# One ring of score buffers over all attention tiles, log1p as a series on VectorE, router logits in four column groups, three slots for Q and K

**Profile.** How to read it: one execution, slowest core, us unless ns; L and a number is a source line. 1 busy time by engine, 2 the same in 40 slices (tenths; PEclk the granted TensorE clock), 3 DMA queues, 4 the chain that set the end, 5 groups by cost and what they waited for, 6 DMA issues and landing times.

```text
span 1419.6 us, 25240 instructions
## 1 busy us (share of the span) xinstructions
PE 1324.9 (93%) x7952; PEld 1124.3 (79%) x7953; DVE 917.1 (65%) x2159; ACT 491.2 (35%) x940; POOL 419.4 (30%) x368
## 2 busy tenths in 40 slices
PE   6999999989982899999999999994989999999999
PEld 5888778778761788888888888883889999989897
DVE  5877787777864688888887787773443434343432
ACT  4666666656651111122112211111122222223222
POOL 5443363363332404152441523502611010101000
PEclk9999999999995899999999999997999999999999
DMA  6544365355323427455475554713512020102000
GB/s 175 150 133 118 113 184 162 94 173 157 99 95 134 158 73 238 164 204 184 141 247 191 175 192 146 255 57 101 175 43 66 0 66 0 66 0 66 0 23 23
DMA packets 67531, 171.89 MB, mean 121 GB/s; under 512 B 9232, under 2 KB 13456, under 8 KB 67472
## 3 DMA queue, kind: packets, MB, share of 16 engines
q0 software_dynamic: 25792, 79.70, 17.6%
q1 hardware_dynamic: 27856, 66.23, 14.4%
q10 hardware_dynamic: 13824, 25.17, 5.2%
HBM read 143.51 MB, written 27.53 MB: 120 GB/s over the span
## 4 chain that ended last, share of the span: by engine, by line
PE 87%; DVE 4%; DMA 3%; POOL 2%; issue 2%; ACT 1%; ACTq 1%; POOLq 0%; DVEq 0%; SPq 0%
PE ps L1038 6%; PE ps L1115 6%; PE ps L1117 6%; PE ps L1116 6%; PE ps L1126 6%; PE ps L1128 6%; PE ps L1053 6%; PE ps L1127 6%; PE ps L1184 4%; PE ps L1166 4%; PE ps L1182 4%; PE ps L1167 4%; PE ps L1183 4%; PE ps L1168 4%; PE ps L1029 3%; PE ps L1030 3%
## 5 line engine op out<-in xcount | busy, mean ns | idle before, releaser
L879 DVE STREAM_TRANSPOSE ps<-ps 32x256 f32<-32x256 f32 x688 | 320.3, 466 | 74.4 <-PE ps L1117 64.8
L371 POOL TENSOR_TENSOR w_lo<-w_raw,w_hi 128x1024 fp32r<-128x1024 f32 x80 | 192.2, 2409 | 178.3 <-DMA w_hi<-chunks 115.8
L741 DVE TENSOR_REDUCE row_max<-ps 128x1 f32<-128x576 f32 x160 | 120.6, 754 | 86.0 <-PE ps L1030 83.5
L1126 PE MATMUL ps<-w_hi,ht_hi 128*128 x344 | 140.9, 410 | 4.4 <-DVE ht_lo L888 4.4
L1115 PE MATMUL ps<-w_hi,xb_hi 128*128 x344 | 138.5, 403 | 4.0 <-DVE xb_lo L872 4.0
L510 ACT ACTIVATE e_sb<-ps,stat,exp_scale 128x576 f32<-128x576 f32 x160 | 133.9, 837 | 21.4 <-DVE stat L752 21.2
L1117 PE MATMUL ps<-w_hi,xb_lo 128*128 x344 | 138.0, 401 | 0.0
L1128 PE MATMUL ps<-w_hi,ht_lo 128*128 x344 | 137.2, 399 | 0.0
L1116 PE MATMUL ps<-w_lo,xb_hi 128*128 x344 | 136.7, 397 | 0.0
L1127 PE MATMUL ps<-w_lo,ht_hi 128*128 x344 | 136.3, 396 | 0.0
L1166 PE MATMUL ps<-xt_hi,w_hi 128*128 (+1 forms) x384 | 133.4, 347 | 1.7 <-DVE xt_lo L928 1.7
(11 more groups left out here) (175 smaller groups left out, 2449.4 us busy)
## 6 DMA issues: line engine op xcount, KB each, us to landing
w_raw<-chunks SPq DMA_DIRECT2D x80, 512.0 KB, 3.3
w_hi<-chunks POOLq DMA_DIRECT2D x16, 2048.0 KB, 12.2
xb<-x_routed ACTq DMA_DIRECT2D x45, 256.0 KB, 2.7
y_routed<-y_sb ACTq DMA_DIRECT2D x43, 256.0 KB, 2.4
k_raw<-k SPq DMA_DIRECT2D x32, 288.0 KB, 3.1
q_pair<-q POOLq DMA_DIRECT2D x32, 288.0 KB, 3.6
k_hi<-k POOLq DMA_DIRECT2D x32, 288.0 KB, 4.6
w_hi<-chunks POOLq DMA_DIRECT2D x16, 512.0 KB, 6.5
```

The lines of the kernel that those rows point to most:

```text
L371: nc.gpsimd.tensor_tensor(w_lo[:, col], w_raw[:, s, :], w_hi[:, col].bitcast(F32), ALU.subtract).then_inc(sm["chunk_lo"], 1)
L879: tr = nc.vector.transpose(ht[32 * c:32 * c + 32, :, rows], h_banks(par)[rows].rearrange("p n (k c i) -> p (n k) c i", c=4, i=32)[:, :, c, :])
L1126: pe.matmul(ps[:, Y_BANK, :], ht_hi[:, k, :], w_hi[:, at], start=(k == 0), stop=False)
```

**Old kernel.**

| | us |
|---|---|
| median of three runs | 1417.6 (1416.62 to 1420.59) |
| the profiled execution | 1421.21, span 1419.6 |
| TensorE busy | 1324.9 (93%) |
| VectorE busy | 917.1 (65%) |
| ScalarE busy | 491.2 (35%) |
| GpSimd busy | 419.4 (30%) |
| attention, first to last score matmul | 12.0 to 414.5 |

**Reference program.**

```python
def _attn_ref(q, k, v, tau):
    scale = 1.0 / np.sqrt(q.shape[-1])
    scores = scale * np.matmul(q, k.transpose(0, 1, 3, 2))
    thresh = np.max(scores, axis=-1, keepdims=True) - tau
    scores = np.where(scores >= thresh, scores, -1000000000.0)
    scores = scores - np.max(scores, axis=-1, keepdims=True)
    attn = np.exp(scores)
    attn = attn / (np.sum(attn, axis=-1, keepdims=True) + 1e-09)
    return np.matmul(attn, v)

def _moe_ref(x, w_gate, w_noise, noise, w1, w2):
    logits = x @ w_gate
    noise_scale = np.log1p(np.exp(x @ w_noise))
    noisy_logits = logits + noise_scale * noise
    top2 = np.argpartition(-noisy_logits, 2, axis=1)[:, :2]
    ...
            h = np.maximum(x[mask] @ w1[e], 0.0)
            out[mask] += top2_w[mask, k, None] * (h @ w2[e])

def _moe2_ref(x, w_in, w_out):
    h = x @ w_in
    g = np.where(h > 0.0, h, alpha * (np.exp(np.minimum(h, 0.0)) - 1.0))
    return g @ w_out
```

**Change tried.** The ring's slot is taken from the tile's number over all batches (`b * TILES + t`), so a slot is always taken again after three tiles, and TensorE always issues the scores of t+2 first in an iteration. The natural logarithm on ScalarE is left out; log1p is a series of five terms on VectorE over three router steps, which makes 15 steps of 13. A tile's logits are four matmuls with 32 columns of weights each, into four groups of PSUM partitions, a copy by ScalarE, and one matmul that sums the groups. The logits begin two tiles later, and the router's steps start two tiles later. Q and K have three slots, and `split_head` waits for the scores of three heads back. ScalarE's loop over batches is unrolled.

```diff
+    HEADS_IN = 3
-        wg = sb("wg", [P, KC, 2 * NE], F32)
+        GP = P // KC
+        wg = sb("wg", [P, KC, GP], F32)
...
-        def slot(t):
-            if t == TILES - 1:
-                return (t - 2) % 3
-            return t % 3 if t < TILES else (t - TILES) % 3
+        def slot(at):
+            return at % 3
...
-        def used_by(t):
-            return t - 3 if t not in (TILES - 1, TILES + 1) else t - 2
...
         X_AT = 7
-        GATE_AT = X_AT + 4
+        PART_AT = X_AT + 2
+        GATE_AT = PART_AT + 4
         G_DONE = GATE_AT + 2 * (NT - 1)
-        RANK_AT = G_DONE + 10
+        RANK_AT = G_DONE + 12
         ROUTE_AT = G_DONE - 1
+        LOG1P = [2.000000007877749, 0.6666631593507906, 0.4002485372356232, 0.2796141883332212, 0.28174657270344106]
...
             def split_head(b, h, route=False):
-                n, s = b * H + h, h % 2
-                if h > 0:
-                    pool.wait_ge(sm["qk_done"], CREDIT + b * TILES + NT * (h - 1))
+                n = b * H + h
+                s = n % HEADS_IN
+                if n >= HEADS_IN:
+                    pool.wait_ge(sm["qk_done"], CREDIT + NT * (n - HEADS_IN + 1))
...
-                nc.scalar.activation(r0[:, :, :], r1[:, :, :], ACT.Ln, bias=1.0).then_inc(sm["z_ln"], 1)
...
+                    if route and PART_AT <= t <= PART_AT + 2 * (NT - 1) and (t - PART_AT) % 2 == 0:
+                        act.wait_ge(sm["part_done"], CREDIT + (b - 1) * NT + (t - PART_AT) // 2 + 1)
+                        copy(gate_t[:, (t - PART_AT) // 2, :], ps[:, O_BANK, 2 * P:3 * P], "gate_ev")
...
-            STEPS, RANK_STEP = 13, 10
+            STEPS, RANK_STEP = 15, 12
...
                 if step == 1:
-                    dve.wait_ge(sm["z_ln"], CREDIT + r + 1)
+                    dve.wait_ge(sm["z_exp"], CREDIT + r + 1)
+                    link(nc.vector.tensor_scalar(r2[:, :, :], r1[:, :, :], 2.0, None, ALU.add))
+                    link(nc.vector.reciprocal(r2[:, :, :], r2[:, :, :]))
+                    link(nc.vector.tensor_tensor(r0[:, :, :], r1[:, :, :], r2[:, :, :], ALU.mult))
+                    link(nc.vector.tensor_tensor(r2[:, :, :], r0[:, :, :], r0[:, :, :], ALU.mult))
+                if step == 2:
+                    link(nc.vector.tensor_scalar(r1[:, :, :], r2[:, :, :], LOG1P[4], None, ALU.mult))
+                    for i in (3, 2, 1):
+                        link(nc.vector.scalar_tensor_tensor(out=r1[:, :, :], in0=r1[:, :, :], scalar=LOG1P[i],
+                                                            in1=r2[:, :, :], op0=ALU.add, op1=ALU.mult))
+                if step == 3:
+                    link(nc.vector.scalar_tensor_tensor(out=r1[:, :, :], in0=r1[:, :, :], scalar=LOG1P[0],
+                                                        in1=r0[:, :, :], op0=ALU.add, op1=ALU.mult))
...
-            def gate(g, r, j):
+            def gate_parts(place, r, j):
                 pe.wait_ge(sm["xt_ev"], CREDIT + 2 * (r * NT + j + 1))
                 for k in range(KC):
-                    mm = pe.matmul(g, xr_t[:, j % 2, k, :], wg[:, k, :], start=(k == 0), stop=(k == KC - 1))
-                return mm.then_inc(sm["gate_done"], 1)
+                    mm = pe.matmul(place[k * GP:(k + 1) * GP, :], wg[:, k, :], xr_t[:, j % 2, k, :], start=True, stop=True)
+                mm.then_inc(sm["part_done"], 1)
+
+            def gate(g, r, j):
+                pe.wait_ge(sm["gate_ev"], CREDIT + r * NT + j + 1)
+                return pe.matmul(g, gate_t[:, j, :], gate_sum[:, :], start=True, stop=True).then_inc(sm["gate_done"], 1)
...
                 for t in range(TILES):
                     ahead = t + 2 < TILES or more
-                    if ahead and used_by(t + 2) < t:
+                    if ahead:
                         scores(t + 2)
                     if t > 1 or route:
                         times_v(t - 2)
+                    if route and PART_AT <= t <= PART_AT + 2 * (NT - 1) and (t - PART_AT) % 2 == 0:
+                        gate_parts(ps[:, O_BANK, 2 * P:3 * P], b - 1, (t - PART_AT) // 2)
                     transpose(t)
-                    if ahead and used_by(t + 2) == t:
-                        scores(t + 2)
```

More of the change, by code:

```diff
@@ L118, in build_program @@
         k_raw = sb("k_raw", [P, S], F32, a)
-        q_pair = sb("q_pair", [P, 2, NT * P], F32R, a)
-        k_hi = sb("k_hi", [P, 2, S], F32R, a)
-        k_lo = sb("k_lo", [P, 2, S], F32R, a)
+        q_pair = sb("q_pair", [P, HEADS_IN, NT * P], F32R, a)
+        k_hi = sb("k_hi", [P, HEADS_IN, S], F32R, a)
+        k_lo = sb("k_lo", [P, HEADS_IN, S], F32R, a)
         v_sb = sb("v_sb", [P, 2, KB + 1, DH], F32, a)
@@ L125, in build_program @@
         fold = sb("fold", [P, DH], F32, a)
+        gate_t = sb("gate_t", [P, NT, P], F32, a)
+        gate_sum = sb("gate_sum", [P, 2 * NE], F32, a)
         e_sb = sb("e_sb", [P, 2, S], F32, a)
@@ L190, in build_program, with score, beside @@
         ps = ctx.enter_context(nc.psum_tensor("ps", [P, 8, 512], F32))
-        def slot(t):
-            if t == TILES - 1:
-                return (t - 2) % 3
-            return t % 3 if t < TILES else (t - TILES) % 3
-        assert TILES % 3 == 1 and TILES % 2 == 0 and H % 2 == 0 and TILES % NT == 0
-        def used_by(t):
-            return t - 3 if t not in (TILES - 1, TILES + 1) else t - 2
-        def score(t):
-            s = 2 * slot(t)
+        def slot(at):
+            return at % 3
+        assert TILES % 2 == 0 and H % 2 == 0 and TILES % NT == 0
+        def score(at):
+            s = 2 * slot(at)
             return ps[:, s:s + 2, 0:HALF]
-        def beside(t):
-            s = 2 * slot(t)
+        def beside(at):
+            s = 2 * slot(at)
             return ps[:, s:s + 2, HALF:512]
@@ L230, in build_program @@
         X_AT = 7
-        GATE_AT = X_AT + 4
+        PART_AT = X_AT + 2
+        GATE_AT = PART_AT + 4
         G_DONE = GATE_AT + 2 * (NT - 1)
-        RANK_AT = G_DONE + 10
+        RANK_AT = G_DONE + 12
         ROUTE_AT = G_DONE - 1
+        LOG1P = [2.000000007877749, 0.6666631593507906, 0.4002485372356232, 0.2796141883332212, 0.28174657270344106]
         names = """carried const0 consts ld_const tau_ld chain exp_less_1
             raw_loaded split_done qk_done max_done inverted stat_done exp_done mask_done pt_done ev_done pv_done o_done
-            xt_tp xt_ev gate_done g_copied z_neg z_exp z_ln gap_ready gap_exp taken_done rank_done rank_read
+            xt_tp xt_ev part_done gate_ev gate_done g_copied z_neg z_exp gap_ready gap_exp taken_done rank_done rank_read
             idx_ready scattered pad_ready padded tab_done
@@ L244, in build_program @@
         sm = {n: sem(n) for n in names}
-        hi_loaded = [sem(f"hi_loaded{i}") for i in range(2)]
+        hi_loaded = [sem(f"hi_loaded{i}") for i in range(HEADS_IN)]
         v_loaded = [sem(f"v_loaded{i}") for i in range(2)]
@@ L396, in split_head @@
                     scatter(x_rows[b % 2], 5, 7)
-                pool.wait_ge(hi_loaded[s], 32 * (b * (H // 2) + h // 2 + 1))
+                pool.wait_ge(hi_loaded[s], 32 * (n // HEADS_IN + 1))
                 pool.wait_ge(sm["raw_loaded"], CREDIT + 32 * (n + 1))
@@ L485, in copy, with router_exp @@
                 nc.scalar.activation(out_, in_, ACT.Copy).then_inc(sm[name], 1)
-            def router_logs(r):
+            def router_exp(r):
                 act.wait_ge(sm["z_neg"], CREDIT + r + 1)
                 nc.scalar.activation(r1[:, :, :], r0[:, :, :], ACT.Exp).then_inc(sm["z_exp"], 1)
-                act.wait_ge(sm["z_exp"], CREDIT + r + 1)
-                nc.scalar.activation(r0[:, :, :], r1[:, :, :], ACT.Ln, bias=1.0).then_inc(sm["z_ln"], 1)
             def router_gap(r):
@@ L505, in exp @@
                         if i % 2 == 0 and i >= 4:
-                            act.wait_ge(sm["gate_done"], CREDIT + (b - 1) * NT + i // 2 - 1)
-                        copy(xr_t[:, (i // 2) % 2, 2 * (i % 2):2 * (i % 2) + 2, :], beside(t)[:, :, 0:P], "xt_ev")
+                            act.wait_ge(sm["part_done"], CREDIT + (b - 1) * NT + i // 2 - 1)
+                        copy(xr_t[:, (i // 2) % 2, 2 * (i % 2):2 * (i % 2) + 2, :], beside(b * TILES + t)[:, :, 0:P], "xt_ev")
                     act.wait_ge(sm["mask_done"], CREDIT + b * TILES + max(t - 1, 0))
-                    nc.scalar.activation(e_sb[:, t % 2, :].rearrange("p (a n) -> p a n", a=2), score(t), ACT.Exp,
-                                         bias=stat[:, slot(t), 0:1], scale=exp_scale[:, 0:1]).then_inc(sm["exp_done"], 1)
+                    nc.scalar.activation(e_sb[:, t % 2, :].rearrange("p (a n) -> p a n", a=2), score(b * TILES + t), ACT.Exp,
+                                         bias=stat[:, slot(b * TILES + t), 0:1], scale=exp_scale[:, 0:1]).then_inc(sm["exp_done"], 1)
                 def evict(t):
@@ L533, in batch @@
                     if route and t == ROUTE_AT:
-                        router_logs(b - 1)
```

(90 more changed lines are left out.)

**Forecast.** The prediction took attention to be bound by TensorE, at about 2.27 us a tile. From 1417.6 us it took off 19 us and added 10 us, about 1409 us, range 1400 to 1419.

**After the run.** New time over old: 0.9960, so close to no change.

The changed kernel took 1413.41 us (median of 9 runs, 1408.4 to 1416.79), the kernel before 1418.42 us (9 runs, 1416.1 to 1423.48): a ratio of 0.9960, 95% interval 0.9941 to 0.9979. The change makes the kernel about 0.5% faster. The two profiled executions lie further apart than the medians (1421.21 and 1408.4 us), so sizes are taken from single waits and not from the spans.

A forecast was written before the change was run, and what follows sets the result against it.

The forecast's parts named there:

- The new wait at the batch's end: At two of three batch boundaries: TensorE waits 3.5 us for Q and K, loses 1.5 us clock; adds 10 us.
- the series in place of the table loads: At the router's logarithm, three batches: removes 7.4 us of waits and about 7 us of clock, gives back 3 us.
- The ring: At a batch's end: 0.6 us idle in each of three tiles goes, 1.7 us a batch, 5 us in all.
- The logits: In the router's logits: 0.25 us less than 0.96 us a tile of rows, 3.5 us over fifteen.
- Behind attention: After attention: the longer chain on VectorE and one copy more cost 1 us.
- The third slot: At the Q and K loads: gains nothing by itself, as TensorE waited for a split only at the start.

**Why the prediction was right, and where its sizes were off.**

I forecast 1409 us (1400 to 1419), 19 us gained and 10 us lost. It came to 1413.4 us, and to 1412.0 in a second comparison: the direction held, and the gain was 5 to 8 us and not 9. That it came so near is in part luck. The series brought far less than I counted, the ring and the logits brought more, and the new wait cost less.

**The main cause.** The ring and the cheaper logits make the kernel faster, and the series on VectorE with its two extra router steps gives much of it back. With the ring alone the kernel took 1411.6 us, 0.9940 of before. With the whole change except the series and its two steps it took 1403.0 us, 0.9877 of before, where the whole change on the same chip took 1412.0 us, 0.9940. So the series and its steps together cost 9 us, as much as the ring gains. In the two traces on that chip TensorE's waits for the next batch's first split fell from 4.4 to 0.3 us, and those for masks and evictions together from 13.1 to 12.2 us. The lowered clock moved from behind the split to behind the table loads and cost 5.1 us in attention in either. TensorE's last work of attention came 6.6 us sooner, so these waits are most of the difference between the traces; where the rest of the 9 us lies isn't shown.

**The new wait at the batch's end: right.** I said that later indices push the load of the next batch's first Q and K behind its need, as the load stands behind the scatters in GpSimd's order, and I put 3.5 us of waiting and 1.5 us of clock at each of two boundaries, 10 us. The trace has 2.77 and 2.01 us of waiting, and 1.7 us of clock behind the first (4 us at 0.87 and 4 us at 0.70): 6.5 us. A second execution had 2.91 and 1.51 us, and 3.4 us of clock: 7.8 us. With the log back on ScalarE but the 15 steps kept, both waits stayed (3.2 and 1.6 us); with 13 steps they fell to 0.3 us in all. The wait hangs on when the indices come, and two tiles decide it. With the load put ahead of the scatters the waits went too, and the kernel took 1406.4 us, 0.9903 of before. That this order by itself gains time isn't shown: 3.2 us of new waits for masks and 3.4 us of lowered clock stood in their place, and on the same chip the change with two slots for Q and K, which keeps the waits for the split, took 1407.4 us.

**The step that failed: the series in place of the table loads.** I counted 7.4 us of waits and 7 us of clock won, and 3 us given back, 11 us net. TensorE waited 2.48 us a batch at the table loads, and at the series 2.67, 1.73 and 2.15 us: 6.6 us of waits came back, not 3. The lowered clock behind these waits cost 1.7 us in all, where behind the table loads it had cost 6.8 us. By the traces that leaves 5.9 us of the 11, and no run shows even that in the time: with the log back on ScalarE and the 15 steps kept the kernel stood at 0.9929 of before, where the change stood at 0.9960 and 0.9940. The nearest run to the change on the same chip, with two slots for Q and K, took 2 us less than this one, so a small gain isn't excluded. I had priced eleven operations of 0.2 us in three tiles, nine of them new. In the second batch two of the eleven lasted 0.85 and 1.33 us, the last of the series and an old one behind it. The changed kernel's timeline there, VectorE, GpSimd and TensorE:

```profile
162.23 1.40 POOL L401 TENSOR_TENSOR k_lo<-k_raw,k_hi 128x576 fp32r<-128x576 f32 x1 [7.61 <-DMA k_raw<-k]
162.84 0.85 DVE L710 SCALAR_TENSOR_TENSOR r<-r 128x40 f32<-128x40 f32 x1
163.60 1.40 POOL L403 TENSOR_TENSOR q_pair<-q_raw,q_pair 64x576 fp32r<-64x576 f32 x1
163.72 1.33 DVE L712 SCALAR_TENSOR_TENSOR r<-g_sb,r 128x40 f32<-128x40 f32 x1
...
166.37 0.83 ACT L510 ACTIVATE e_sb<-ps,stat,exp_scale 128x576 f32<-128x576 f32 x1 [1.72 <-DVE stat L775]
...
167.13 0.66 PE L1065 MATMUL ps<-ident,p_sb 128*128 128x128 f32 x4 [2.04 <-DVE p_sb L783]
```

Each ends with the subtraction of GpSimd beside it; the exponential then waits 1.72 us for its statistics, and TensorE 2.04 us for the mask. In the fourth batch the same two lines took 0.95 and 1.34 us, and the wait was 2.15 us. In the third they took 0.20 us each with no subtraction beside them, and the first wait behind them was only 0.25 us; the 1.48 us that followed stand behind an old router operation (L718), which began beside a subtraction and took 1.23 us.

**The ring: right, and too small.** I counted the three gaps of 0.6 us at each batch's end, 5 us. They went, and with the ring alone the kernel took 8.5 us less (5.7 to 11.4 by the interval). The first batch, which runs at full clock throughout, accounts for 2.1 us, three batches for 6.3. The rest can be the clock: in the two profiled executions the lowered clock cost 8.6 us of attention before and 3.4 us with the ring alone. One execution each doesn't show that the ring is the reason.

**The logits: right, and too small.** I allowed 0.25 us off the 0.96 us for a tile of rows. The changed kernel's TensorE timeline has the four column groups behind attention and the sum inside it:

```profile
140.63 0.29 PE L1016 MATMUL ps<-gate_sum,gate_t 128*128 128x16 f32 x2
140.78 0.38 PE L1056 MATMUL ps<-k_hi,q_pair 128*128 128x288 f32 x1
...
416.58 0.43 PE L1011 MATMUL ps<-xr_t,wg 128*32 128x128 f32 x8
...
416.94 0.40 PE L1016 MATMUL ps<-gate_sum,gate_t 128*128 128x16 f32 x2
```

The next instruction starts 0.36 us behind the groups and 0.15 us behind the sum, 0.51 us together. The old form held TensorE for 0.89 us inside a batch (139.21 to 140.10 us). That is 0.38 us less, 5.7 us over fifteen, not 3.5. No run has the logits alone, so what they bring in time isn't shown. The change without the series and its steps stands 9 us below the ring alone, by ratios from two chips; 5.7 us of it would be the logits, and 1.4 us the table loads, behind which TensorE waits 2.0 us a batch there and not 2.48.

**Behind attention: right.** I put 1 us on the longer chain. From the copy of the logits to the last indices it went from 7.6 us (432.11 to 439.75) to 8.4 us (418.59 to 426.96).

**The third slot: right.** I said that it gains nothing by itself. With two slots again the kernel took 1407.4 us, 0.9914 of before, and waited for the same split as with three (3.99 and 1.43 us).

**What to carry to other kernels.**

Before a step is added to a side chain, look at what stands behind the chain's result in another engine's order: here two more router steps on VectorE delayed a load on GpSimd that had nothing to do with the router, and with the log on ScalarE either way they took the kernel from 0.9877 to 0.9929 of before. When a stall of one engine is traded for work on another, price the work in the tiles where it lands, and by how long such operations take with the other engines' work beside them. Where a change has several parts, one kernel without each part tells which of them gives the gain back; here the change without its series and the two steps is 9 us faster than the change.

**What the runs showed of the hardware that was not expected.**

Small VectorE operations between buffers in SBUF (5 to 80 elements a partition) that began beside a GpSimd `tensor_tensor` lasted to its very end. Not all did: reciprocals and reductions kept their time. The kernel before, third batch:

```profile
287.80 1.41 POOL L399 TENSOR_TENSOR k_lo<-k_raw,k_hi 128x576 fp32r<-128x576 f32 x1 [3.05 <-DMA k_hi<-k]
287.82 1.41 DVE L772 TENSOR_SCALAR row_den<-row_sum 128x5 f32<-128x5 f32 x1
289.17 1.41 POOL L401 TENSOR_TENSOR q_pair<-q_raw,q_pair 64x576 fp32r<-64x576 f32 x1
289.26 0.19 DVE L773 RECIPROCAL row_rcp<-row_den 128x5 f32<-128x5 f32 x1
289.37 1.32 DVE L727 TENSOR_TENSOR picked<-pick,r 128x80 f32<-128x80 f32 x1
```

The changed kernel with the next batch's load put ahead of the scatters, at a wait of 2.18 us that it adds:

```profile
292.92 1.43 POOL L399 TENSOR_TENSOR k_lo<-k_raw,k_hi 128x576 fp32r<-128x576 f32 x1 [9.33 <-DMA k_raw<-k]
...
292.98 1.39 DVE L755 COPY spots<-idx_f 128x10 f32<-128x10 f32 x1
294.29 1.48 DVE L757 COPY picks<-pick 128x40 f32<-128x40 f32 x2
294.31 1.41 POOL L401 TENSOR_TENSOR q_pair<-q_raw,q_pair 64x576 fp32r<-64x576 f32 x1
...
297.60 1.12 PE L1063 MATMUL ps<-ident,p_sb 128*128 128x128 f32 x4 [2.18 <-DVE p_sb L781]
```

An operation on 5 elements a partition took 1.41 us and not 0.17, a copy of 10 took 1.39 us and not 0.17; the reciprocal beside a subtraction took its usual 0.19 us, and so did a reduction (0.19 us at 278.20 us, 1.1 us before a subtraction ended). The hold can outlast one GpSimd operation. In the changed kernel's second batch two follow each other, and the scaling of 5 elements ends with the second (141.65 for 141.62 us), with a wait of TensorE of 0.85 us at 143.5 us behind it:

```profile
138.61 3.04 DVE L795 TENSOR_SCALAR row_den<-row_sum 128x5 f32<-128x5 f32 x1
139.26 2.36 POOL L372 TENSOR_TENSOR w_lo<-w_raw,w_hi 128x1024 fp32r<-128x1024 f32 x1
```

The Trainium skill, "GPSIMD Engine Reference", section "1. Specifications", says that GpSimd's way into SBUF is shared with VectorE, with contention for VectorE instructions in a two-port mode or with two inputs in SBUF. The rows agree for the `TENSOR_TENSOR` and `SCALAR_TENSOR_TENSOR` operations, which have two such inputs. That the one-input copies and scalings were in a two-port mode no run here shows, but they stood still as well. The hold accounts for the wait of 0.25 us behind the series in one batch and of 2.04 us in another, and for the wait of 2.18 us that came where the split was moved to.

A switch of ScalarE's function table, two in a batch in the kernel before, took 1.28 us each way, and the next activation began 0.01 to 0.02 us behind it.
